# Expert tiles of h turned by VectorE and through memory instead of by TensorE, in a fused attention, MLP and mixture-of-experts kernel

## The diff under test

VectorE transposes h from PSUM in blocks of 32 x 32 into h_sb (without relu); GpSimd writes h_sb to memory and reads it back in four parts that put each block on its partitions (h_t). ScalarE's relu of h_t is the upper part, and VectorE's maximum and subtraction the lower part, in four pieces of 32 tokens each. Tiles 0 and 1 are still transposed by TensorE. TensorE's round t is now: first product of tile t + 2, second product of tile t. ScalarE instead of VectorE gates the result, and GpSimd copies the gate. In GpSimd's round the write of tile t + 2 comes last. In a round with weights to split, ScalarE and VectorE split the first four chunks before the round's other work and the last four after it; the first four no longer wait for the second product of the tile before. The last tile but one has buffers of its own for the split h.

```diff
+    h_dram = nc.dram_tensor("h_by_quadrant", [TMAX, P, EF], F32, kind="Internal").ap()
...
         @block.tensor
...
             def first_product(t):
                 order, off = load_sched(pe, R_ORD, t, 1, E), load_sched(pe, R_OFF, t, 0, WCH)
                 pe.wait_ge(xg_lo_done, t * 2 + 1)
-                pe.wait_ge(relu_done, t)
+                pe.wait_ge(h_turned, t * 2 - 5)
                 pe.wait_ge(e_lo_done, upto(e_lo_done, order * WCH - WCH // 2))
                 half_product(off, 0, range(0, 6))
                 pe.wait_ge(xg_lo_done, t * 2 + 2)
-                half_product(off, 0, range(6, 12))
+                half_product(off, 0, range(6, 12)).then_inc(half_done, 1)
+                pe.wait_ge(h_turned, t * 2 - 4)
                 half_product(off, 1).then_inc(w1e_done, 1)
...
-            half_product(0, 0, range(6, 12))
-            half_product(0, 1).then_inc(w1e_done, 1)
+            half_product(0, 0, range(6, 12)).then_inc(half_done, 1)
+            half_product(0, 1, range(0, 6))
             transpose_x(3)
-            second_product(1, 0, range(6, EKT)).then_inc(w2e_done, 1)
-
+            half_product(0, 1, range(6, 12)).then_inc(w1e_done, 1)
+            second_product(1, 0, range(6, 7))
             pe.wait_ge(sched_ready, 1)
+            first_product(3)
+            second_product(1, 0, range(7, EKT)).then_inc(w2e_done, 1)
+
+            def finish_tile(t, aside=False):
+
+                order, off = load_sched(pe, R_ORD, t, 1, E), load_sched(pe, R_OFF, t, 0, WCH)
+                pe.wait_ge(y_done, upto(y_done, t))
+                pe.wait_ge(e_lo_done, upto(e_lo_done, order * WCH))
+                pe.wait_ge(h_lo_done, upto(h_lo_done, t * 2 + 2))
+                second_product(t, off, aside=aside).then_inc(w2e_done, 1)
+
             before_last, last_tile = tiles_less(pe, 2), tiles_less(pe, 1)
             with pe.Fori(2, before_last) as t:
-
-                pe.wait_ge(relu_done, t + 1)
-                pe.wait_ge(h_lo_done, upto(h_lo_done, t * 2))
-                transpose_h(t)
-                first_product(t + 1)
-                order, off = load_sched(pe, R_ORD, t, 1, E), load_sched(pe, R_OFF, t, 0, WCH)
-                pe.wait_ge(h_lo_done, upto(h_lo_done, t * 2 + 2))
-                pe.wait_ge(y_done, upto(y_done, t))
-                pe.wait_ge(e_lo_done, upto(e_lo_done, order * WCH))
-                second_product(t, off).then_inc(w2e_done, 1)
...
+                first_product(t + 2)
+                finish_tile(t)
+            finish_tile(before_last, True)
+            finish_tile(last_tile)
...
         @block.scalar
...
+                if not isinstance(t, int) or t > 2:
+                    act.wait_ge(w1e_done, t)
                 for c in range(2):
                     act.wait_ge(tx_done, t * 2 + (c + 1))
                     act.activation(xg_hi[:, 2 * c:2 * c + 2].rearrange("p k t -> p (k t)"),
                                    x_half(t, c), ACT.Copy).then_inc(xg_hi_done, 1)
...
+            def upper_h(t, landed=None, aside=False):
+                hi = h_tiles(t, aside)[0]
+                if not early_tile(t):
+                    act.wait_ge(h_in, landed if landed is not None else t * 64 - 64)
+                    for i in range(4):
+                        tokens = slice(32 * i, 32 * i + 32)
+                        act.activation(hi[:, :, tokens], h_t[:, i].rearrange("p c k b -> p (c k) b"), ACT.Relu).then_inc(h_hi_done, 1)
+                    return
...
+            def finish(t):
+
+                act.wait_ge(w2e_done, upto(w2e_done, t + 1))
+                act.wait_ge(idx_s_copied, t + 1)
+                act.activation(y_sb[:], PS[:, y_bank(t), :], ACT.Copy, scale=gate_s[:]).then_inc(y_done, 1)
...
-            with act.Fori(2, last_tile) as t:
+            def halves(t):
+
+                upper_x(t + 2)
                 act.wait_ge(w2e_done, upto(w2e_done, t))
                 upper_h(t)
+                finish(t - 1)
...
+            def split_and(t, halves):
+
                 nxt = load_sched(act, R_SPLIT, t, 0, E - 1)
                 with act.If(nxt > 0):
-                    split_expert(nxt)
-                relu(t + 1)
-                upper_x(t + 2)
-            act.wait_ge(w2e_done, upto(w2e_done, last_tile))
-            upper_h(last_tile)
+                    act.wait_ge(w1e_done, t)
+                    split_expert(nxt, range(0, KT))
+                    halves(t)
+                    split_expert(nxt, range(KT, WCH))
+                with act.Else():
+                    halves(t)
...
         @block.vector
...
+            def lower_h(t, aside=False):
+                hi, lo = h_tiles(t, aside)
+                if not early_tile(t):
+                    for i in range(4):
+                        dve.wait_ge(h_hi_done, t * 4 + (i + 1))
+                        tokens = slice(32 * i, 32 * i + 32)
+                        last = dve.scalar_tensor_tensor(lo[:, :, tokens], h_t[:, i].rearrange("p c k b -> p (c k) b"), 0.0,
+                                                        hi[:, :, tokens].bitcast(F32), ALU.max, ALU.subtract)
+                    last.then_inc(h_lo_done, 2)
+                    return
...
+            def turn_h(t, written=None):
+
+                parts = h_sb[:].rearrange("p (j c n) -> p j c n", j=4, c=2)
+                if not isinstance(t, int) or t > 2:
+                    dve.wait_ge(h_out, t * 16 - 32 if written is None else written)
+                for c in range(2):
+                    if c == 0:
+                        dve.wait_ge(half_done, t - 1)
+                    else:
+                        dve.wait_ge(w1e_done, t + 1)
+                    dve.transpose(parts[:, :, c].rearrange("p j (k b) -> p j k b", k=4),
+                                  PS[:, c, :].rearrange("p (k j a) -> p j k a", k=4, j=4)).then_inc(h_turned, 1)
...
             lower_h(1)
-            finish(0)
             lower_x(2)
+            turn_h(2)
             lower_x(3)
-            finish(1)
-            last_tile = tiles_less(dve, 1)
-            with dve.Fori(2, last_tile) as t:
+
+            def turns(t):
+
+                turn_x(t + 2)
+                turn_h(t + 1)
+                lower_x(t + 2)
                 lower_h(t)
-                turn_x(t + 2)
...
+            def split_and(t, turns):
+
                 nxt = load_sched(dve, R_SPLIT, t, 0, E - 1)
                 with dve.If(nxt > 0):
-                    split_expert(nxt)
-                lower_x(t + 2)
-                finish(t)
+                    split_expert(nxt, range(0, KT))
+                    turns(t)
+                    split_expert(nxt, range(KT, WCH))
+                with dve.Else():
+                    turns(t)
...
         @block.gpsimd
...
             def copy_idx(t):
 
+                pool.tensor_copy(gate_s[:], meta_of(t, slice(0, 1))).then_inc(gate_copied, 1)
                 pool.tensor_copy(idx_s[:], meta_of(t, slice(1, 2))).then_inc(idx_s_copied, 1)
...
+            def write_h(t):
+
+                pool.wait_ge(h_turned, t * 2 - 2)
+                pool.sem_inc(h_go, 1)
+                to = h_dram[t] if isinstance(t, int) else h_dram[bass.ds(t, 1)].rearrange("o p n -> (o p) n")
+                pool.dma_start(to, h_sb[:]).then_inc(h_out, 16)
+
+            def read_h(t, written=None):
+
+                pool.wait_ge(h_out, t * 16 - 16 if written is None else written)
+                if not isinstance(t, int):
+                    pool.wait_ge(h_lo_done, upto(h_lo_done, t * 2))
+                pool.sem_inc(h_go, 1)
+                parts = h_dram[t:t + 1] if isinstance(t, int) else h_dram[bass.ds(t, 1)]
+                for j in range(4):
+                    pool.dma_start(h_t[32 * j:32 * j + 32].rearrange("a i c k b -> a i (c k b)"),
+                                   parts[:, :, 256 * j:256 * (j + 1)].rearrange("o (i a) n -> (o a) i n", a=32)).then_inc(h_in, 16)
...
             fetch_rows(4)
-            send_y(1)
-            last_tile = tiles_less(pool, 1)
-            with pool.Fori(2, last_tile) as t:
+            write_h(2)
+            read_h(2)
+            write_h(3)
+            third_last, before_last, last_tile = (tiles_less(pool, n) for n in (3, 2, 1))
+            with pool.Fori(2, before_last) as t:
+                land_y(t - 2)
+                copy_idx(t - 1)
                 keep_meta(t + 2)
                 fetch_rows(t + 3)
-                land_y(t - 1)
-                copy_idx(t)
-                pool.drain()
-                send_y(t)
-            land_y(last_tile - 1)
-            finish_y(last_tile, True)
+                read_h(t + 1)
+                send_y(t - 1)
+                write_h(t + 2)
...
```

More of the change, by code:

```diff
@@ L294, in build @@
         with ExitStack() as ph:
+            sb("below_h2", [P, 4 * KT * TB + 12 * TB], F32, ph)
+            h2_hi = sb("h2_hi", [P, EKT, P], F32R, ph)
+            h2_lo = sb("h2_lo", [P, EKT, P], F32R, ph)
+        with ExitStack() as ph:
```

(124 more changed lines are left out.)

## What the kernel has to compute

```python
def _moe2_ref(x, w_gate, w1, w2):          # x 3072x512, w1 8x512x1024, w2 8x1024x512
    logits = x @ w_gate
    expert_idx = np.argmax(logits, axis=1)
    ...
    for e in range(E):
        mask = expert_idx == e
        if not mask.any():
            continue
        xe = x[mask]
        h = np.maximum(xe @ w1[e], 0.0)
        ye = h @ w2[e]
        out[mask] = gate_w[mask, None] * ye
    return out.astype(np.float32)
```

## Where the time went without the edit

| | |
|---|---|
| median of 3 runs | 985.08 us |
| the profiled execution's own time | 988.54 us |
| its span | 986.7 us |
| PE busy | 969.8 us (98%) |
| DVE busy | 642.2 us (65%) |
| ACT busy | 584.3 us (59%) |
| POOL busy | 466.2 us (47%) |
| granted TensorE clock, mean | 0.994 |

### One profiled run, no edit

One profiled execution on the slowest core, in us unless ns is written; L12 is line 12 of the kernel. 1 busy time (PEld: TensorE's weight loads), 2 busy tenths in 40 slices (PEclk: granted clock), 3 DMA queues, 4 the chain that ended last, 5 costly groups with the idle time before them and its releaser, 6 DMA issues. The chain is left out here.

```text
span 986.7 us, 19282 instructions
## 1 busy us (share of the span) xinstructions
PE 969.8 (98%) x5928; PEld 790.3 (80%) x5929; DVE 642.2 (65%) x1095; ACT 584.3 (59%) x1250; POOL 466.2 (47%) x496
## 2 busy tenths in 40 slices
PE   7999999999999999999999999999999999999997
PEld 5787777888888888788888888887888888888886
DVE  4787788867876787687768778864633634536332
ACT  5899778766766776676767767842523424325221
POOL 2696355444564465447445645633333333335332
PEclk8999999999999999999999999999999999999999
DMA  8999613940792097029200121204741511511111
GB/s 295 341 398 380 251 43 125 365 153 1 242 355 87 0 344 253 0 88 351 73 0 32 40 89 43 75 22 147 218 148 47 213 45 45 206 45 42 33 43 37
DMA packets 60191, 141.02 MB, mean 143 GB/s; under 512 B 6695, under 2 KB 12455, under 8 KB 60144
## 3 DMA queue, kind: packets, MB, share of 16 engines
q1 hardware_dynamic: 51120, 119.06, 34.7%
q0 software_dynamic: 8720, 21.31, 7.0%
q10 hardware_dynamic: 304, 0.04, 0.0%
HBM read 68.85 MB, written 72.32 MB: 143 GB/s over the span
## 5 line engine op out<-in xcount | busy, mean ns | idle before, releaser
L533 PE MATMUL PS<-xs,weights 128*128 (+1 forms) x1152 | 280.8, 392 | 0.0
L1512 POOL TENSOR_TENSOR g_lo<-g_sb,g_hi 128x512 fp32r<-128x512 f32 x96 | 124.9, 1301 | 263.8 <-ACT g_hi L1000 263.8
L533 PEld LDWEIGHTS PS<-xs,weights 128*128 128x128 f32 x1152 | 213.7, 188 | 43.9
L692 PE MATMUL PS<-weights,g_hi 128*128 128x512 f32 x768 | 238.0, 391 | 1.5 <-POOL g_lo L1512 0.9
L692 PEld LDWEIGHTS PS<-weights,g_hi 128*128 128x128 f32 x768 | 143.1, 188 | 35.1 <-issue 3.1
L692 PE MATMUL PS<-weights,g_lo 128*128 128x512 f32 x384 | 149.5, 389 | 0.0
L981 ACT ACTIVATE b_ln<-PS,cf 128x512 f32<-128x512 f32 x96 | 66.0, 687 | 130.7 <-PE PS L533 130.4
L567 PE MATMUL PS<-weights,xg_hi 128*128 (+1 forms) x432 | 136.1, 396 | 2.1 <-DVE xg_lo L1169 1.6
L576 PE MATMUL PS<-weights,h_hi 128*128 (+1 forms) x432 | 133.5, 390 | 1.4 <-DVE h_lo L1184 1.4
L1515 POOL TENSOR_TENSOR den<-den,b_r 128x512 f32<-128x512 f32 x96 | 128.0, 1333 | 3.7 <-ACT b_r L1008 3.4
L1220 DVE SCALAR_TENSOR_TENSOR den<-den,b_r 128x512 f32<-128x512 f32 x96 | 66.0, 688 | 76.6 <-POOL den L1515 76.5
(11 more groups left out here) (215 smaller groups left out, 1519.8 us busy)
## 6 DMA issues: line engine op xcount, KB each, us to landing
rows_by_expert<-pad_rows SPq DMA_DIRECT2D x16, 1799.0 KB, 20.9
e_raw<-w_exp SPq DMA_DIRECT2D x34, 512.0 KB, 6.1
qk<-qk_all SPq DMA_DIRECT2D x32, 420.0 KB, 5.9
rows_by_expert<-pad_rows SPq DMA_DIRECT2D x8, 1542.0 KB, 20.7
vw<-v_all SPq DMA_DIRECT2D x32, 384.0 KB, 6.0
rows_by_expert<-pad_rows SPq DMA_DIRECT2D x8, 1285.0 KB, 18.8
w_raw<-w_mlp SPq DMA_DIRECT2D x16, 512.0 KB, 6.2
pad_rows<-rows_by_expert POOLq DMA_DIRECT2D x100, 64.0 KB, 2.2
```

What stands on the lines that cost most here:

```text
L533: last = pe.matmul(PS[:, H_BANK + f % 2, :], w[:, wp], rhs, start=k == 0, stop=k == 3 * KT - 1)
L692: last = pe.matmul(PS[:, ACC_BANK + s, :], gp[:, f % 2, s * P:(s + 1) * P], w[:, wp], start=f == 0 and k == 0, stop=f == FT - 1 and k == 2)
L1512: pool.tensor_tensor(g_lo[:, q], g_sb[:], g_hi[:, q].bitcast(F32), ALU.subtract).then_inc(g_lo_done, 1)
```

## A guess before measuring

TensorE was taken to bound the kernel, with 11.82 us per round of an expert tile. 23 us removed, less 4.5 us for late splits and 2.5 us for filling the pipeline, gave 16 us off: 969 us, range 962 to 982.

## Timing with the edit

The edit cost 2.8% of the run time.

The changed kernel takes 1013.9 us, the median of 4 runs (1011.97 to 1015.2), beside 986.38 us for the kernel before in the same comparison: a ratio of 1.0281 (95% interval 1.0249 to 1.0313). It is slower by 28 us, and nothing like the 969 us forecast.

A forecast was written before the change was run, and what follows sets the result against it.

The forecast's parts named there:

- GpSimd's issues: GpSimd's round: four reads of h 2.2 us, write 0.6, fetches 2.8, store 1.03; about 8 us of 10.94 with small copies.
- The transposes off TensorE: TensorE's rounds: h transposes of 0.88 us leave it for 25 of 27 tiles, 22.0 us off.
- slow case: GpSimd's serial loop of issues and waits becomes the limit: 13 us per round, about 1014 us; chance of slower 0.08.
- h has some 4 us to spare: Return of h through memory: with landings of 2.2 us and tiles two rounds ahead, some 4 us remain to spare.
- for some microseconds: Landings of h under bursts of weight loads may use up the spare 4 us, costing some microseconds.
- The splits ahead of the turns: VectorE's rounds with splits: four 1.22 us chunks ahead of the turns delay xg_lo; TensorE waits 1.1 us four times, 4.5 us.
- Filling the pipeline: After the schedule, with turns directly between products, filling the pipeline costs about 2.5 us.
- the wait of 1.2 us at the last tile: TensorE's wait of 1.2 us for the last tile's h_lo should go too.

The follow-up runs named there:

- the one with the store in the middle: Changed kernel with GpSimd's store issued between the row fetches and the reads of h: 989.5 us; with all eight chunks split after the round's work too, 1001.1 us.
- neither ring nor contention: Changed kernel with the store between fetches and reads of h, and later experts' weight loads cut to 64 of 1024 columns: 975.5 us, ratio 0.9872.

## Review

### Why the prediction was wrong

The forecast was 969 us, 16 us faster: 22 us of transposes and 1.2 us of a wait gone, 4.5 us for late splits and 2.5 us for filling the pipeline given back. Measured: 1013.9 us beside 986.4 us. The step that failed is the one from GpSimd's issues (about 8 us in a round of 10.94 us) to time to spare: the landing of its store, which it waits for in every round, was put at nothing in that sum, and it measured 2.8 us in quiet rounds and up to 9.1 us under the weight loads.

**The main cause.** The change sends h through memory in the same rounds in which the next expert's weights are loaded, and puts the landing of GpSimd's store at the head of a ring that has no slack: store lands, GpSimd copies gate and index, ScalarE gates, the first four weight chunks are split behind the gating, rows are fetched meanwhile, x is turned, TensorE begins the next first product. The landing is 2.8 us in quiet rounds and up to 9.1 us under the loads, and six rounds are about 16.5 us long instead of 11.0: 33 of the 45 us between forecast and measurement. With the weight loads cut to a sixteenth and nothing else changed, the kernel took 985.7 us, 28 us less, while the same cut took nothing from the kernel before (985.9 us). With the bytes of h cut instead it took 992.0 us. And with all the traffic in place, but GpSimd's store issued ahead of the four reads of h instead of behind them, it took 989.5 us.

**The transposes off TensorE, 22.0 us.** Right as work removed, wrong as time. TensorE's busy time fell by 10.2 us only: after stretches with idle time its granted clock is lower. In the changed kernel (start and end us, length, busy us of PE, PEld, DVE, ACT and POOL, granted clock, DMA share, GB/s):

```profile
740.00:760.00 20.00, 20.00 (x89) 16.45 (x88) 7.28 (x14) 4.16 (x11) 14.16 (x25) 1.00 0.42 128
760.00:780.00 20.00, 16.77 (x73) 13.29 (x72) 10.33 (x17) 9.46 (x18) 8.76 (x18) 1.00 0.67 213
780.00:800.00 20.00, 14.26 (x52) 11.21 (x51) 8.98 (x13) 5.48 (x10) 10.05 (x19) 0.83 0.68 189
800.00:820.00 20.00, 20.00 (x89) 16.52 (x88) 8.71 (x18) 5.51 (x14) 13.38 (x26) 1.00 0.44 144
```

The kernel before shows a granted clock of 1.00 in all four stretches. Here TensorE is busy for 16.8 and 14.3 us of 20 (first number after the length), and the mean granted clock of 780 to 800 us is 0.83, so part of it ran at 1.2 GHz instead of 2.4. The matmuls of the remaining work took 959.6 - (969.8 - 22.0) = 11.8 us more busy time. A round of weight loads costs twice: the wait, and slower matmuls behind it.

**GpSimd's issues, about 8 us in a round of 10.94 us.** The size was right: 8.2 us. What was left out is the landing of the store, waited for at the head of the round; the forecast's slow case named such waits, without a price. With its 2.8 us the ring is 11.0 us long, a shade above TensorE's 10.94 us, even in a quiet round. Nothing was left for a late landing. The number of issues was not the point: with ScalarE issuing the five DMAs of h, quiet rounds took 10.88 us and the whole kernel still 1011.4 us.

**h has some 4 us to spare, by the 2.2 us in which fetched rows land.** This priced the landing of h by that of 64 KB of rows, and by a median over the stage. In quiet rounds the reads of h landed in 2.8 us; under weight loads h landed in up to 8.8 us and the store in up to 9.1 us. Late landings were in the trace before, almost without effect: its stores too landed in up to 6.3 us, and GpSimd waited for them for 3.6 us in all. The forecast named bursts as a risk "for some microseconds"; they were 28 us. TensorE itself hardly waited for h (once, 2.1 us, from 700 us on); it waited 21.9 us for x, whose turn waited 91.3 us for its rows, and 10.2 us for the gating.

**The splits ahead of the turns, 4.5 us.** Too much where the landings are on time: with the store ahead of the reads of h and the loads cut, TensorE waited 2.6 us for x in the first of the four rounds with splits and not at all in the other three. But the splits stand behind ScalarE's gating, which waits for GpSimd's copies, so they hand on every late landing. Splitting after the round's work made the changed kernel 5.5 us faster and the one with the store in the middle 11.6 us slower.

**Filling the pipeline, 2.5 us.** About right. With neither ring nor contention TensorE was busy for 34.1 us of the 40 us from 680 to 720 us, against 39.1 us before: 5.1 us lost, of which 2.6 us are the wait behind the first splits.

**What the sum lacked even so.** That kernel took 975.5 us, 6.5 us over the forecast. GpSimd's closing drain, after the last store has landed, took 5.1 us there and 4.4 us in the changed kernel, against 0.2 us before; the forecast had no such term. And the wait of 1.2 us at the last tile did not go: TensorE waited 2.8 us for the gating of the last two.

**The slow case** was forecast with the right time, about 1014 us, from rounds of a steady 13 us. The mean round was 12.8 us (280.8 us for 22 rounds between the stores at 703.7 and 984.5 us), but not steady: 11.0 us in most rounds without loads and about 16.5 us with them. That the time agrees is luck. The case was given a chance of 0.08; a store that lands in 2.8 us, as in the trace before, and the forecast's own 8 us make 10.8 of the 10.94 us of a round, and that deserved much more.

What stays open: how the 9 us of a late landing divide between the queue it is in and the shared engines, and why GpSimd's closing drain is longer (the change took a drain of about 2 us out of each of its rounds; no run here puts it back). The Trainium skill (DMA: Bandwidth & Descriptors, "Anatomy of one DMA") gives about 2.0 us plus bytes over 436 GB/s for a DMA of GpSimd, an estimate of 2.6 us for the 256 KB store; the trace agrees in quiet rounds, with 2.8 us. The same page ("Queues, rings and completion order") says that each DMA engine takes turns between the queues that have work. No run here measures such turns; what the runs show is that with one weight chunk in flight at a time the longest landing of the store fell from 9.1 to 5.5 us and the kernel to 1002.4 us.

### What to carry to other kernels

When work leaves the bottleneck engine for a path through memory, add up the ring that the new path closes, across all engines and with every landing in it, and price the landings for the busiest stretch of the DMA engines, not by their median; a ring within a few tenths of the round has no slack, whatever each engine's busy share. In an engine's in-order round, issue a transfer whose landing opens the next round as early as its data allow, but behind what others need first: putting one store ahead of the reads was worth 24 us here, and putting it ahead of the row fetches too made the kernel 24 us slower than the change had left it. An edit that helps while an upstream wait is late can hurt once that wait is gone, so test it again after each repair.

### What the runs showed of the hardware

- A 256 KB indirect store landed in 2.8 us with the DMA engines lightly loaded and in up to 9.1 us with 512 KB weight chunks and h in flight; the median stayed 2.8 us, so only the largest value of the row tells.
- GpSimd's issue of a row fetch was held up by 2.7 us in two of 22 rounds, with nothing in the profile that it waited for ("issue"), and this made them 13.8 and 13.7 us long. With the weight loads cut the same two fetches were held up by the same 2.7 us, so the weight loads are not its cause. The first of them in the changed kernel:

```profile
818.74 1.78 POOL L1637 DMA_DIRECT2D pad_rows<-rows_by_expert  x3 [1.31 <-issue]
823.21 0.55 POOL L1637 DMA_DIRECT2D pad_rows<-rows_by_expert  x1 [2.68 <-issue]
```

- VectorE turned 128x512 of h out of PSUM in 0.68 us, where the turn of x of the same size out of SBUF, with another access pattern, took 1.09 us. Which of the two differences makes it was not tried.
- GpSimd's drain at the end of the kernel took 0.2 us where each round of its loop had a drain of its own, 4.4 us in the changed kernel without these, and 2.9 us where ScalarE issued the five transfers of h in each round. What sets it was not tried further.
